# Gates moved to the end of each period, inverses turned behind the subtractions, diagonal products in two runs, expert tiles turned ahead of the token copies

### What is the reference?

```python
for t in range(S):                       # attention; k_n is k over its norm
    y[:, :, t] = einsum('bhd,bhde->bhe', q[:, :, t], state)
    v_old = einsum('bhde,bhd->bhe', state, k_n[:, :, t])
    state += b_t * einsum('bhd,bhe->bhde', k_n[:, :, t], v[:, :, t] - v_old)
x = maximum(0.01 * (x @ w_in), x @ w_in) @ w_out            # MLP
e = argmax(x @ w_gate); gate_w = softmax(x @ w_gate)[e]     # experts
eom = 1 / (1 + exp(-(x @ w_output_gate)))
out = gate_w * eom[e] * (maximum(x @ w1[e], 0) @ w2[e])
```

### Which lines change?

In `order`, the gate of period g stands ahead of the last 8 pieces of period g instead of behind two pieces of period g+1. The subtractions (`ks`) stand ahead of the turning of the inverse, with more pieces between them and the first solve stage. By the arithmetic of `order`, in periods 1 to 3 the first solve stage now comes behind 14 pieces (before: 12 in period 1, 9 in periods 2 and 3), the turn behind 74 (before: 70, then 58) and the norms behind 77 (before: 74, then 66). The second chunk's diagonal products are cut in two runs with pieces between them. A token row is scattered ahead of the last addition, and in the experts' loop the turn of the next tile stands ahead of the token and weight copies and waits for four of the tile's five loads, the fifth having a semaphore of its own.

```diff
--- before.py
+++ after.py
@@ -72,7 +72,7 @@
             ([(h * D, (h + 1) * D)] if h * D // P == ((h + 1) * D - 1) // P
              else [(h * D, ((h + 1) * D) // P * P), (((h + 1) * D) // P * P, (h + 1) * D)])]
 XT_DMAS = 16 * len(XT_PARTS)
-TILE_DMAS = 16 * (NB + 1)
+TILE_DMAS = 16 * NB
 EXPERT_DMAS = 16 * (NB + 1)
 FIRST_MOVES = 5
 KT_DMAS = 16 * (1 + 4 * NB)
@@ -102,15 +102,13 @@
         out.extend(("q", 1, s) for s in range(4))
         mlp(100.0, PAIR_PIECES)
     else:
-        mlp(2.6)
-        out.append(("gate", g - 1, 0))
         mlp(3.9)
         out.append(("rank", g - 1, 0))
-        mlp(5.2 if g == 1 else 2.6)
+        mlp(6.5)
     if g + 1 < NG:
+        out.append(("ks", g + 1, 0))
         out.append(("inverse", g + 1, 0))
-        out.append(("ks", g + 1, 0))
-        mlp(2.6)
+        mlp(2.6 if g == 0 else 5.2)
         for s in range(STAGES):
             out.append(("solve", g + 1, s))
             mlp(2.6 if s + 1 < STAGES else 2.0)
@@ -118,6 +116,8 @@
             assert n % PAIR_PIECES >= NF1, n
             if g + 2 < TURNED:
                 out.append(("diag", g + 2, 0))
+                mlp(2.0)
+                out.append(("diag", g + 2, 1))
                 out.append(("norms", g + 2, 0))
         out.append(("out", g + 1, 0))
         if g + 2 < NG:
@@ -132,7 +132,12 @@
                 out.append(("turn", g + 2, 0))
                 mlp(2.7)
                 out.append(("norms", g + 2, 0))
-    if g == NG - 1:
+    if g + 1 < NG:
+        right_done = PIECES - LEFT_ONLY * HB
+        out.extend(("mlp", g, i) for i in range(n, right_done + HB))
+        out.append(("gate", g, 0))
+        n = right_done + HB
+    else:
         last = PIECES - (NPR - 1) * HB
         out.extend(("mlp", g, i) for i in range(n, last))
         out.append(("gate", g, 0))
@@ -290,7 +295,7 @@
         rows_scattered = sem("rows_scattered"); rows_free = sem("rows_free")
         plan_step = sem("plan_step"); pads_scattered = [sem(f"pads_scattered{i}") for i in range(NE)]
         w_loaded = [sem(f"w_loaded{i}") for i in range(NE)]
-        tile_loaded = sem("tile_loaded"); xt2_ready = sem("xt2_ready")
+        tile_loaded = sem("tile_loaded"); mark_loaded = sem("mark_loaded"); xt2_ready = sem("xt2_ready")
         h2_mm = sem("h2_mm"); relu_lo = sem("relu_lo"); relu_hi = sem("relu_hi")
         y_mm = sem("y_mm"); y_ready = sem("y_ready"); mark_copied = sem("mark_copied"); mark_taken = sem("mark_taken"); y_free = sem("y_free"); stored = sem("stored")
         pool_passed = sem("pool_passed"); passed = sem("passed"); act_passed = sem("act_passed"); pe_passed = sem("pe_passed")
@@ -359,7 +364,7 @@
             for q in range(NB):
                 eng.dma_start(xq[q * BS:(q + 1) * BS, :, :, :].rearrange("j t k i -> j t (k i)"),
                               slots[first, q * QW:(q + 1) * QW].rearrange("(t j) c -> j t c", t=NB)).then_inc(tile_loaded, 16)
-            eng.dma_start(xmark, slots[first, MARKS:ROW]).then_inc(tile_loaded, 16)
+            eng.dma_start(xmark, slots[first, MARKS:ROW]).then_inc(mark_loaded, 16)
 
         def experts_tiles(eng, e):
 
@@ -470,6 +475,7 @@
             sp.wait_ge(mark_copied, begin + 1)
             load_tile(sp, slice((NE - 1) * REGION, (NE - 1) * REGION + P))
             sp.wait_ge(tile_loaded, begin * TILE_DMAS + TILE_DMAS)
+            sp.wait_ge(mark_loaded, begin * 16 + 16)
             sp.sem_inc(passed, 1)
 
         @block.gpsimd
@@ -516,9 +522,12 @@
             def scatter_rows(i):
                 g, lo, hi = PARTS[i]
                 pool.wait_ge(gate_step, ROUTED[i + 1])
-                pool.wait_ge(x2_added, ADDED * (2 * g + hi // 2))
+                pool.wait_ge(x2_added, ADDED * (2 * g + hi // 2) - 1)
                 pool.sem_inc(pool_passed, 1)
-                for s in range(lo, hi):
+                for s in [*range(lo, hi - 2), hi - 1, hi - 2]:
+                    if s == hi - 2:
+                        pool.wait_ge(x2_added, ADDED * (2 * g + hi // 2))
+                        pool.sem_inc(pool_passed, 1)
                     pool.indirect_dma_start(slots[:, :], bass.IndirectOffsetOnAxis(slot_i[:, s:s + 1].bitcast(U32), 0),
                                             rows[:, s, :], None).then_inc(rows_scattered, 16)
                 if g + 1 < NG:
@@ -957,6 +966,7 @@
             first_tiles = experts_tiles(dve, 0)
             dve.wait_ge(tile_loaded, TILE_DMAS)
             turn_tile()
+            dve.wait_ge(mark_loaded, 16)
             dve.tensor_copy(mark[:, :], xmark).then_inc(mark_copied, 1)
             begin = 0
             for e in range(NE):
@@ -965,14 +975,15 @@
                     i = j + begin
                     dve.wait_ge(h2_mm, i * 2 + 1)
                     dve.tensor_scalar(h2[:, 0:NF2 // 2, :], x2p[:, 0, :].rearrange("p (m t) -> p m t", m=4), 0.0, None, ALU.max).then_inc(relu_lo, 1)
+                    dve.wait_ge(h2_mm, i * 2 + 2)
+                    dve.wait_ge(tile_loaded, i * TILE_DMAS + 2 * TILE_DMAS)
+                    turn_tile()
                     dve.wait_ge(mark_copied, i + 2)
                     dve.wait_ge(y_free, i + 1)
                     dve.tensor_copy(token[:, :], mark[:, 1:2])
                     dve.tensor_copy(weight[:, :], mark[:, 0:1]).then_inc(mark_taken, 1)
-                    dve.wait_ge(h2_mm, i * 2 + 2)
-                    dve.wait_ge(tile_loaded, i * TILE_DMAS + 2 * TILE_DMAS)
-                    turn_tile()
                     dve.wait_ge(mark_taken, i + 1)
+                    dve.wait_ge(mark_loaded, i * 16 + 32)
                     dve.tensor_copy(mark[:, :], xmark).then_inc(mark_copied, 1)
                     dve.wait_ge(y_mm, i + 1)
                     dve.tensor_scalar(y_sb, hp[:, 0, 0:DM], weight[:, 0:1], None, ALU.mult).then_inc(y_ready, 1)
@@ -980,9 +991,11 @@
 
         @block.tensor
         def _(pe):
-            def diag_scores(g):
-
-                if g == 0:
+            def diag_scores(g, pieces):
+
+                if 0 not in pieces:
+                    pass
+                elif g == 0:
                     pe.wait_ge(kt_loaded, 32)
                 else:
                     pe.wait_ge(kt_loaded, 32 + KT_DMAS * g)
@@ -991,14 +1004,15 @@
                 else:
                     pe.wait_ge(diag_ready, g)
                 banks = x2p if g < 2 else hp
-                for r in range(R):
+                for r in range(pieces[0] * RH, pieces[-1] * RH + RH):
                     for q in range(NB):
                         for a in range(2):
                             src, k = (yt, NB - 1 - q) if g == 0 and a == 1 else (kts, q)
                             block = src[a * HI:a * HI + D, r, k * BS:(k + 1) * BS]
                             ins = pe.matmul(banks[q * BS:(q + 1) * BS, a, r * BS:(r + 1) * BS], block, block, start=True, stop=True)
-                ins.then_inc(diag_mm, 1)
-                diagonals[0] = g + 1
+                if pieces[-1] == 1:
+                    ins.then_inc(diag_mm, 1)
+                    diagonals[0] = g + 1
 
             pair_done, diagonals, scored = [0], [0], [0]
 
@@ -1158,6 +1172,8 @@
                 g, lo, hi = PARTS[i]
                 pe.wait_ge(gate_step, ROUTED[i] + 6)
                 bank = rank_bank(i)
+                if i < NG - 1:
+                    pe.wait_ge(x2_added, ADDED * 2 * (g + 1))
                 ohv = oh[:, lo:hi, :].rearrange("p s e -> p (s e)")
                 pe.matmul(bank[:, lo * NE:hi * NE], upper[:, :], ohv, start=True, stop=True)
                 pe.matmul(bank[:, (B + lo) * NE:(B + hi) * NE], ones[:, :], ohv, start=True, stop=True).then_inc(rank_mm, 1)
@@ -1196,7 +1212,7 @@
             pe.wait_ge(consts, 12)
             for n in range(WARM_UP):
                 pe.matmul(hp[:, 1, 0:DM], ones[:, :], padrows[:, 0:DM], start=True, stop=True)
-            diag_scores(0)
+            diag_scores(0, (0, 1))
             pe.wait_ge(perm_ready, 1)
             pe.wait_ge(beta_loaded, 16 * B)
             pe.matmul(hp[:, 0, 0:NG * BS], perm[:, :], beta_in[:, :, :].rearrange("p c i -> p (c i)"),
@@ -1225,7 +1241,7 @@
                         ins = pe.transpose(hp[:, 1, j * P:(j + 1) * P], route_t[:, j * P:(j + 1) * P], ident[:, :])
                     ins.then_inc(route_turned, 1)
             outputs(0)
-            diag_scores(1)
+            diag_scores(1, (0, 1))
             for i in range(2):
                 pe.wait_ge(win_loaded[i], 16 * KD)
 
@@ -1238,7 +1254,7 @@
                     elif kind == "solve":
                         solve(gg, n)
                     elif kind == "diag":
-                        diag_scores(gg)
+                        diag_scores(gg, (n,))
                     elif kind == "out":
                         outputs(gg)
                     elif kind == "k":
```

### What did one profiled run look like?

The page is one execution under the profiler, slowest core; times in us unless marked ns, Lnnn a source line. Parts: engine busy times, 40 slices in busy tenths (PEclk is TensorE's granted clock), DMA queues, the critical chain, the costliest instruction groups (busy, mean ns, idle before and its releaser), DMA issues.

```text
span 1067.3 us, 24099 instructions
## 1 busy us (share of the span) xinstructions
PE 1020.0 (96%) x10052; PEld 895.0 (84%) x10052; DVE 480.5 (45%) x1093; ACT 192.5 (18%) x338; POOL 321.3 (30%) x436
## 2 busy tenths in 40 slices
PE   7689998999998999999999999999899999999995
PEld 6478988989988899989998999999577887878784
DVE  6736464385475647483748433635121212212121
ACT  4512121121411242122412111211000000000000
POOL 1468702840088007810594000100322210101010
PEclk8769998999999999999999999999999999999998
DMA  6813211420501150023100059005367451111110
GB/s 154 205 30 75 61 32 31 91 59 4 116 5 25 39 104 17 2 62 57 34 1 33 2 142 243 32 1 134 100 166 190 118 138 42 31 37 37 37 37 11
DMA packets 82170, 73.02 MB, mean 68 GB/s; under 512 B 43823, under 2 KB 70545, under 8 KB 82048
## 3 DMA queue, kind: packets, MB, share of 16 engines
q1 hardware_dynamic: 74512, 47.63, 20.4%
q0 software_dynamic: 7104, 23.90, 7.3%
q10 hardware_dynamic: 464, 0.20, 0.1%
HBM read 55.40 MB, written 12.09 MB: 63 GB/s over the span
## 4 chain that ended last, share of the span: by engine, by line
PE 81%; DVE 6%; POOL 5%; DMA 4%; issue 3%; ACT 1%; SPq 0%; POOLq 0%; DVEq 0%
PE x2p L1152 20%; PE hp L1122 18%; PE x2p L1266 13%; PE hp L1275 13%; PE att L1075 4%; PE att L1066 3%; PE att L1009 2%; PE att L1091 2%; PE att L1086 2%; DMA late<-in_w_out 2%; POOL arena L320 2%; POOL arena L324 2%; DMA out<-arena,token 2%; PE hp L1009 1%; DVE late L805 1%
## 5 line engine op out<-in xcount | busy, mean ns | idle before, releaser
L1122 PE MATMUL hp<-xt,win 128*128 128x256 f32 x1152 | 260.6, 384 | 1.6 <-DVE arena L721 1.6
L1122 PEld LDWEIGHTS hp<-xt,win 128*128 128x128 f32 x1152 | 217.7, 191 | 31.3 <-issue 1.7
L1152 PE MATMUL x2p<-wb,late 128*128 128x200 f32 x1344 | 236.2, 335 | 0.6 <-DVE late L805 0.6
L1152 PEld LDWEIGHTS x2p<-wb,late 128*128 128x128 f32 x1344 | 226.7, 190 | 3.4 <-DVE late L805 0.9
L1266 PEld LDWEIGHTS x2p<-arena 128*128 128x128 f32 x1152 | 133.9, 194 | 11.6 <-DVE arena L955 5.7
L1266 PE MATMUL x2p<-arena 128*128 128x128 f32 x1152 | 134.3, 277 | 4.3 <-DVE arena L955 4.3
L1275 PE MATMUL hp<-arena 128*128 128x384 f32 x384 | 127.8, 486 | 0.0
L608 ACT COPY late<-hp 128x512 f32<-128x512 f32 x96 | 56.2, 585 | 302.9 <-PE hp L1122 302.9
L1275 PEld LDWEIGHTS hp<-arena 128*128 128x128 f32 x384 | 71.1, 190 | 44.5
L805 DVE SCALAR_TENSOR_TENSOR late<-late 128x512 f32<-128x512 f32 x96 | 71.3, 743 | 78.9 <-ACT late L608 78.5
L565 POOL DMA_INDIRECT out<-arena,token x28 | 27.9, 998 | 248.5 <-DVE arena L978 248.5
(11 more groups left out here) (165 smaller groups left out, 942.0 us busy)
## 6 DMA issues: line engine op xcount, KB each, us to landing
arena<-slots SPq DMA_DIRECT2D x116, 48.0 KB, 1.8
arena<-in_qt SPq DMA_DIRECT2D x12, 384.0 KB, 6.4
arena<-in_w SPq DMA_DIRECT2D x12, 384.0 KB, 15.4
arena<-in_w SPq DMA_DIRECT2D x3, 1536.0 KB, 20.4
arena<-in_w POOLq DMA_DIRECT2D x12, 384.0 KB, 6.2
arena<-in_w POOLq DMA_DIRECT2D x3, 1536.0 KB, 12.6
xt<-arena SPq DMA_DIRECT2D x69, 48.0 KB, 2.0
late<-in_w_out SPq DMA_DIRECT2D x4, 768.0 KB, 8.6
```

What stands on the lines that cost most here:

```text
L1122: ins = pe.matmul(hp[:, m % 2, j * PAIR_T:(j + 1) * PAIR_T], win[:, k, f * P:(f + 1) * P], xt[:, (2 * g + pair) % 3, k, :], start=(k == 0) ...
L1152: ins = pe.matmul(x2p[:, (NPR * pr + i) % 2, 0:HALF_N], held, wb[:, i, m, :], start=(m == 0), stop=(m == HB - 1))
```

### What were the times without the change?

| what | value |
|---|---|
| median of three runs | 1069.6 us |
| the profiled execution's own time | 1069.02 us |
| its span in the profile | 1067.3 us |
| TensorE matmul busy | 1020.0 us (96%) |
| VectorE busy | 480.5 us (45%) |
| GpSimd busy | 321.3 us (30%) |
| ScalarE busy | 192.5 us (18%) |
| mean granted TensorE clock | 0.971 of full speed |
| share of TensorE in the chain that ended last | 81% |

### Did it help?

Faster: a run takes 1.2% less time than it did.

The change takes 1057.6 us (median of four, 1055.68 to 1059.79) against 1069.88 us before (median of four, 1068.99 to 1071.64). The ratio is 0.9884, with a 95% interval of 0.9856 to 0.9911: 12.3 us less. The profiled execution of the change is its slowest (1059.79 us, span 1057.9 us against 1067.3), so the two traces differ by 9.4 us only. In every kernel here the executions spread over some microseconds, by and large the longer ones with a lower mean granted clock (the change: 0.974 to 0.979).

A forecast was written before the change was run, and what follows sets the result against it. TensorE was taken to set the end, its waits counting microsecond for microsecond. The terms gave 1069.6 - 8.2 + 5.7 = 1067.1 us, lowered to 1066.0 because the added waits were likelier too large; range 1061.5 to 1070.5.

The forecast's parts named there:

- The step that failed: Second chunk's diagonal products: the halved run moves work and removes none; no gain counted.
- The waits before the solve and the rank product: First solve stage's waits for subtractions over four periods, minus 4.6 us; rank product's wait for the gate, minus 1.8.
- The added waits: First product, periods 1 to 3: VectorE's turn adds about 1.7 us in period 1, 2.0 each in 2 and 3; plus 5.7.
- Between the MLP and the first tile: TensorE's 4.1 us wait for the first tile: one token row leaves before the last addition, minus 1.3 us.
- The two later tile waits: The other two tile waits, 1.0 us together: half of it saved, minus 0.5 us.
- The strongest way to the other side: GpSimd's inversion ends behind the subtractions, VectorE stalls, the solve waits 2 us more in three periods: 1072 us.

### Why was the prediction wrong?

The forecast was 1066.0 us with 1061.5 to 1070.5 as the range; the kernel takes 1057.6, 12.3 us less than before. The direction was right. The gain was mis-sized, and one step was wrong outright.

**The main cause of the measured gain** is that TensorE, which sets the end nearly throughout, waits less: its waits for the subtractions, the gate and the expert tiles fell from 11.5 to 2.2 us, against 3.8 us of new ones, and most of those removed gave back more than their own length. Each part of the change was also tried alone on the kernel before. The new order of gates, subtractions and inverses took 5.0 us off (ratio 0.9953, 0.9928 to 0.9978) and is the largest part. The scatter and the experts' loop took 3.5 us off (0.9967, 0.9948 to 0.9987). The cut of the diagonal products took 2.4 us off (0.9978, 0.9950 to 1.0006), which is not clear of nothing by its time; what shows it is in the profiles, below. They sum to 10.9 of the 12.3 us, each known to 2 or 3 us only.

The two profiles differ by 9.4 us, since the profiled execution of the change is the slowest of its four. By steps of the forecast these are 2.3 us gained around the diagonal products (forecast: nothing), 8.6 for the waits before the solve and the rank product (forecast: 6.4), 4.7 lost to new waits for the activations (forecast: 5.7), 1.65 gained ahead of the first expert tile (1.3) and 1.6 behind it (0.5).

**The step that failed: cutting the run of diagonal products in two was said to move work and remove none.** It was put at nothing, without a reason. In one run, the 256 records of diagonal products stopped for 2.06 us midway, with no wait that the profile shows, and then the 32 output products behind them took 6.23 us instead of 3.66. The granted clock was 0.50 from 173 to 178 us, the lower of TensorE's two levels (1.2 of 2.4 GHz), and 1.00 again from 179 us. With six full-size product pieces between the halves the clock stayed at 1.00, and the stretch, less those pieces, went from 10.9 to 7.2 us (to 6.9 when nothing else was changed). With the halves joined again and the product pieces put behind them, it was these that ran slow, 4.37 us instead of 2.30. The part of period 0 that holds this work took 76.3 to 78.4 us in the five profiles with the uncut run and 73.9 to 74.8 in the three with the cut. The Trainium skill, page "TensorE: Matmul & The Clock Gate", section "Part 1: The HAM clock gate", says that a monitor of TensorE's activity sets this clock to either 1.2 or 2.4 GHz; the trace agrees, with a granted clock of 0.50 and 1.00 and 6.23 against 3.66 us for the same records.

Two things stay open here. The stop itself is unexplained: it came behind the 157th record in all five profiles with the uncut run (2.03 to 2.33 us, each with a fallen clock behind it) and in none of the three with the cut, which show a stop of 0.5 to 0.8 us within the output products. And no run separates the stop from the tiny products as what brought the clock down. In three of the five profiles it fell while TensorE still stood, in one as it went on, and in one 1.5 us after that; with the cut, the same 256 records with full-size pieces between them did not bring it down. The idle time stood in the list of waits as "issue", and the page's row of the granted clock has 0.8 for 160 to 187 us; the prediction counted only waits with a named releaser.

**The waits before the solve and the rank product, forecast as 4.6 and 1.8 us saved.** Both are gone, and this term was too small: the parts of periods 1 to 4 that held them became 8.6 us shorter, 2.2 more than the waits. Of these, 1.0 us is the first solve stage taking 1.55 us and no longer 1.80, four times; the other 1.2 us is not traced to single lines. The granted clock of these parts is 1.00 in both profiles, so it is not the clock there. It can be in other executions: of the eight solve waits of about 2 us in the four profiles of kernels with the old order, three were followed by a fallen clock, and the two hidden pieces behind them took about 4.5 us instead of 2.86. The four profiles with the new order have neither such waits nor such falls in periods 1 to 4. Two such waits an execution, with 1.6 us lost behind three of eight, are 1.2 us, an estimate from these profiles. It would fit the 5.0 us that the order alone gained in the timed executions against 3.8 in its profile; with one profile of each kernel it is not shown.

**The added waits, forecast as 5.7 us.** The sum came near, and in part by luck. The first product waited for the activations in periods 1, 2 and 3, 1.48 us each, and from that product to the end of the period it took 1.0, 1.9 and 1.9 us more than before, 4.7 in all. The forecast put this down to VectorE's 1.95 us of turning the diagonal blocks inside a stretch without slack. With that step moved out of the stretch each wait fell by 0.5 us only and each period by 0.6, since VectorE then idled 0.83 us ahead of its second activation. In periods 2 and 3 what is left is likely the place of the norms, which the forecast did not price: they moved from ahead of the hidden layer into it, and GpSimd's scaling behind them held two of VectorE's operations, for 2.87 and 2.85 us in period 2, where it had held one for 2.47. In period 1 both were held before as well, so they are no cause of the growth there. The share of the norms is not shown, as no run moved them alone. The Trainium skill, page "SBUF — State Buffer", section "Terms", says that VectorE and GpSimd share a port pair that one holds for a whole instruction while the other is blocked; the trace agrees, with VectorE's 0.42 us sum taking 2.87 us in period 1 and ending 0.3 us behind GpSimd's 3.27 us one.

**Between the MLP and the first tile, forecast as 1.3 us.** It was 1.65. The row no longer waits for the last addition, and its queue and the tile's first load start 1.0 us earlier. The other 0.6 us is the turn of the tile, which no longer waits for the fifth load; the forecast had no term for it.

**The two later tile waits, forecast as half of 1.0 us.** They went altogether and were worth 1.5 us in the spacing of the tiles (10.88 and 11.47 us against 10.52 for the tiles they delayed, and 0.1 each on the next), with 0.1 more on the first tile. The turn no longer waits for the preceding store. A further 1.6 us hangs on the clock of the first tile: its first layer takes 7.2 us when the clock fell in or behind the wait ahead of it and 5.6 when not. In the kernel before it fell, behind a wait of 4.1 us; with the wait at 2.0 to 2.2 us it fell in two profiles, the change's among them, and not in two. With more filler products in the kernel before, so that 0.98 us of the wait was left, the first layer took 5.62 us.

**The strongest way to the other side**, GpSimd's inversion ending behind the subtractions, came in part: in three periods of the change VectorE waited 1.2 us for it ahead of turning the inverse (in one before). No solve stage of the change waited in periods 1 to 4, so it cost TensorE nothing there.

### What carries over to other kernels?

Where TensorE sets the end, price a wait with the work behind it: look at the granted clock of the next few microseconds and compare the duration of the same instructions elsewhere. Idle time that no releaser is named for is a wait too. A long run of tiny products deserves a look of its own; here six full-size pieces between its halves took away both the stop and the fall of the clock. Before a block of work is moved to another place, look at what it starts on the neighbouring engine and what that holds up, besides its own length.

### What was not expected of the hardware?

Although TensorE is busy for 96% of the span in the kernel before and after, the clock fell behind 256 tiny products with one stop of about 2 us, in five profiles of five, and behind single waits of about 2 us between stretches of full-size work in three cases of eight. After waits of 2.0 to 2.2 us for the first tile the same 48 records took 5.62 us in two kernels and 7.16 and 7.25 in two others. Executions of one unchanged kernel ranged from 1064.3 us (clock 0.976) to 1074.7 us (0.968), which is nearly as much as the whole change brings.
